# The low halves of the first expert's weight chunks: made by VectorE instead of GpSimd during attention

### What is the reference?

```python
# attention, twice: 32 packs per head look at 576 keys, then 576 queries look at the packs
def sm_attn(qq, kk, vv):
    s = scale * qq @ kk.T            # per batch (8) and head (8), head_dim 64
    a = exp(s - max(s)); a = a / (sum(a) + 1e-9)
    return a @ vv
p_packed = sm_attn(p, k, v)
out = sm_attn(q, p_packed, p_packed)
x = out.transpose(0, 2, 1, 3).reshape(4608, 512)

# mixture of 8 experts, one per token (D 512, F 1024)
logits = x @ w_gate; e = argmax(logits); gate = softmax(logits)[e]
x = gate * (relu(x @ w1[e]) @ w2[e])

# dense layer (512 -> 2048 -> 512)
r = relu(x @ w_in)
out = (s * r * r + b) @ w_out        # all float32
```

### What does the change do?

GpSimd's `round_low` goes. VectorE's own `round_low`, which stood behind the attention loop, is defined ahead of it, and is also called in the loop for chunks 0 to 6, in iterations 2, 4, ... 14, behind the sum of the first softmax (`sum_keys`) and ahead of `sum_packs`. It waits for the high half of the same chunk, which ScalarE writes in the same iteration.

```diff
@@ GpSimd
-            def round_low(n):
-                pool.wait_ge(hi_done, n + 1)
-                nc.gpsimd.tensor_tensor(part(0, 1, n * CH, CH), raw[n % 2][:], part(0, 0, n * CH, CH), ALU.subtract).then_inc(conv, 1)
-
...
                 sum_logits(b)
                 if b >= 1:
                     scatter(b - 1, J // 2)
-                if b < EARLY - 1:
-                    round_low(b)
@@ VectorE
+            def round_low(n):
+                dve.wait_ge(hi_done, n + 1)
+                dve.wait_ge(conv, n)
+                at = n // NCH * WBUF
+                nc.vector.tensor_tensor(part(at, 1, n % NCH * CH, CH), raw[n % 2][:], part(at, 0, n % NCH * CH, CH), ALU.subtract).then_inc(conv, 1)
+
...
                 if it < UNITS:
                     sum_keys(it)
+                if it >= 2 and it % 2 == 0 and it // 2 < EARLY:
+                    round_low(it // 2 - 1)
                 if 2 <= it <= UNITS + 1:
                     sum_packs(it - 2)
                     out_logits(it - 2)
```

More of the change, by code:

```diff
@@ L1139, in _ @@
             nc.vector.tensor_scalar(w_off[:], e_i[:], float(WBUF), None, ALU.mult).then_inc(tables, 1)
[L1141 to L1145, removed]
             round_low(EARLY - 1)
```

### What does the profiler show before the change?

How to read it: one execution, slowest core, us unless ns; L and a number is a source line. 1 busy time by engine, 2 the same in 40 slices (tenths; PEclk the granted TensorE clock), 3 DMA queues, 4 the chain that set the end, 5 groups by cost and what they waited for, 6 DMA issues and landing times.

```text
span 1579.7 us, 24276 instructions
## 1 busy us (share of the span) xinstructions
PE 1471.8 (93%) x8664; PEld 1181.3 (75%) x8665; DVE 486.1 (31%) x777; ACT 469.3 (30%) x793; POOL 408.8 (26%) x268
## 2 busy tenths in 40 slices
PE   7878429999999999995999999999999999999998
PEld 5555328888888888884788888888888888888886
DVE  4767831111111111111423232232323223232322
ACT  6555212222222222222223232232222223222222
POOL 0344557275383675303700000000000000000000
PEclk9888659999999999998999999999999999999999
DMA  9878464242242342212201000010100001000000
GB/s 275 245 222 237 127 201 145 73 146 99 94 146 69 124 146 94 99 34 89 72 14 41 14 34 13 13 40 7 40 13 33 13 13 40 7 33 0 27 0 27
DMA packets 51917, 124.75 MB, mean 79 GB/s; under 512 B 8224, under 2 KB 14368, under 8 KB 50720
## 3 DMA queue, kind: packets, MB, share of 16 engines
q1 hardware_dynamic: 31904, 83.13, 16.3%
q10 hardware_dynamic: 14016, 22.10, 4.1%
q0 software_dynamic: 5952, 18.88, 3.8%
HBM read 90.76 MB, written 33.33 MB: 79 GB/s over the span
## 4 chain that ended last, share of the span: by engine, by line
PE 91%; DVE 4%; issue 2%; DMA 1%; ACT 1%; SPq 0%; POOL 0%; DVEq 0%; ACTq 0%; POOLq 0%
PE psum L647 18%; PE psum L649 18%; PE psum L648 18%; PE psum L727 9%; PE psum L728 8%; PE psum L729 8%; PE psum L486 2%; PE psum L691 2%; PE psum L715 1%; PE psum L656 1%; PE psum L592 1%; PE psum L550 1%; PE psum L529 1%; DMA weights_raw<-in_moe_w_dram 1%; DVE x_rows L1068 1%
## 5 line engine op out<-in xcount | busy, mean ns | idle before, releaser
L1193 DVE SCALAR_TENSOR_TENSOR s_r_r<-r_relu,s_col 128x512 f32<-128x512 f32 x144 | 113.0, 785 | 452.0 <-ACT r_relu L938 452.0
L647 PE MATMUL psum<-weights_split,gT_hi 128*128 128x512 f32 x576 | 229.8, 399 | 1.9 <-DVE gT_lo L1195 1.9
L727 PE MATMUL psum<-yT_hi,weights_split 128*128 128x512 f32 x576 | 228.2, 396 | 1.4 <-issue 1.4
L728 PE MATMUL psum<-yT_lo,weights_split 128*128 128x512 f32 x576 | 228.3, 396 | 0.0
L729 PE MATMUL psum<-yT_hi,weights_split 128*128 128x512 f32 x576 | 228.1, 396 | 0.0
L648 PE MATMUL psum<-weights_split,gT_hi 128*128 128x512 f32 x576 | 227.3, 395 | 0.0
L649 PE MATMUL psum<-weights_split,gT_lo 128*128 128x512 f32 x576 | 227.2, 394 | 0.0
L938 ACT ACTIVATE r_relu<-psum 128x512 f32<-128x512 f32 x144 | 86.4, 600 | 463.9 <-PE psum L729 463.9
L389 POOL TENSOR_TENSOR weights_split<-weights_raw,one 128x1024 fp32r<-128x1024 f32 x70 | 134.7, 1924 | 263.9 <-PE psum L649 247.5
L450 POOL DMA_INDIRECT y_gathered<-y_by_slot,tpos x36 | 34.4, 956 | 579.2 <-PE psum L715 577.2
L391 POOL TENSOR_TENSOR weights_split<-weights_raw,weights_split 128x1024 fp32r<-128x1024 f32 x70 | 169.2, 2417 | 5.5
(11 more groups left out here) (142 smaller groups left out, 1800.4 us busy)
## 6 DMA issues: line engine op xcount, KB each, us to landing
weights_raw<-in_moe_w_dram SPq DMA_DIRECT2D x64, 512.0 KB, 3.4
x_slot<-x_by_expert ACTq DMA_DIRECT2D x40, 256.0 KB, 2.6
y_by_slot<-y_slot ACTq DMA_DIRECT2D x40, 256.0 KB, 2.0
k_sb<-in_k_dram SPq DMA_DIRECT2D x16, 576.0 KB, 6.4
q_sb<-in_q_dram SPq DMA_DIRECT2D x16, 576.0 KB, 6.5
v_sb<-in_v_dram SPq DMA_DIRECT2D x48, 192.0 KB, 5.4
out_dram<-out_sb SPq DMA_DIRECT2D x9, 1024.0 KB, 3.8
weights_raw<-in_moe_w_in_dram SPq DMA_DIRECT2D x8, 512.0 KB, 3.6
```

Of the source, the lines that this page charges most:

```text
L647: nc.tensor.matmul(dst, lhs[0][:, col:col + P], rhs[0], start=first_, stop=False)
L727: nc.tensor.matmul(ps[:, HFB + f % 2, :], w[0], yT[0][:, k_, :], start=(k_ == 0), stop=False)
L728: nc.tensor.matmul(ps[:, HFB + f % 2, :], w[0], yT[1][:, k_, :], start=False, stop=False)
L1193: nc.vector.scalar_tensor_tensor(sq[par][:], rel[:], s_col[:], rel[:], ALU.mult, ALU.mult).then_inc(sq_done, 1)
```

### How fast was the old version?

| | before |
|---|---|
| median of 3 runs | 1583.5 us (1577.95 to 1586.36) |
| the profiled execution's own time | 1581.47 us |
| its span in the trace | 1579.7 us |
| TensorE busy | 1471.8 us (93%) |
| VectorE busy | 486.1 us (31%) |
| ScalarE busy | 469.3 us (30%) |
| GpSimd busy | 408.8 us (26%) |
| TensorE busy from 100 to 180 us | 63.25 us of 80 |
| VectorE busy from 100 to 180 us | 63.29 us of 80 |
| granted TensorE clock from 20 to 100, and 100 to 180 us | 0.88, 0.80 |

### What did the forecast say?

In attention no single engine was taken as full; the chain of waits between TensorE and VectorE bounds it. Hold-ups removed less added VectorE work gave about 3.7 us, plus 1 us for clock: 1583.5 - 4.7, about 1579 us, range 1569 to 1587.

### Did it help?

New time over old: 0.9973, so close to no change.

The changed kernel takes 1579.83 us (median of 20 runs, 1575.37 to 1585.35) against 1583.68 us before (20 runs, 1577.95 to 1591.67). The ratio is 0.9973, with a 95% interval from 0.9963 to 0.9983: some 4 us faster (2.7 to 5.9 us by the interval), which is under half a per cent and clear of noise.

A forecast was written before the change was run, and what follows sets the result against it.

The forecast's parts named there:

- the three hold-ups on the chain: Attention: GpSimd's low half shuts VectorE out of small operations at 135.9 us, 158 us and last; removal gives 2.1, 0.8, 2.4 us.
- the hold-ups before 120 us: Early attention: DMA engines 80% busy and TensorE has gaps no engine explains, so nothing was counted there.
- VectorE's own work: Attention: seven added subtractions of 1.23 us, 8.6 us in all; about half counted as path in affected stretches, about 0.8 us twice.
- The strongest case against: Attention: VectorE waits for ScalarE's high half in all seven iterations, outputs come 1.5 us later each; about 1588 us, no separate chance.
- The clock: Attention: a chain with fewer gaps may keep TensorE's granted clock, 0.80, higher for some microseconds; 1 us added.
- The rival: Experiments' theory B, not in the prediction: hold-ups cost nothing, gain comes from chunk buffers freed earlier for loads; no chance given.

### Why was the prediction right?

The forecast was 1579 us, a gain of 4.7 us, with no change beyond half a per cent as the likeliest case. Measured were 1579.83 us and a gain of 3.9 us.

**The main cause.** While GpSimd's subtraction of 128x1024 elements ran, 2.4 us, VectorE could not finish the small operations that choose the experts, 96x48 elements with both operands in SBUF. In GpSimd's order the subtraction stood behind the sum of a batch's gate logits and three transfers to DRAM, and VectorE came to the choice of expert for the same batch at about that time (in the trace before the sum ends at 110.82 us, the comparison starts at 114.19 us and the subtraction at 114.36 us). So they met in six of eight batches: an operation of 0.20 us took up to 2.62 us, 10.6 us in excess over attention. With the subtraction gone from GpSimd the comparison takes 0.20 us in every batch. Four runs bear it out, against 1583.8 to 1584.5 us for the kernel before on their chips. With GpSimd's operation replaced by a fill that reads nothing, and nothing added to VectorE, the kernel took 1580.05 us. With the subtraction left on GpSimd but moved to where VectorE reads PSUM, 1579.85 us. With a subtraction put back on GpSimd at the old place beside VectorE's, 1584.19 us, so the gain was gone. With GpSimd's operation doubled, 1590.15 us, 6.4 us above the kernel before.

The Trainium skill, "SBUF — State Buffer", section "Who interferes with whom", says that a VectorE instruction with two SBUF inputs contends with a GpSimd instruction that reads SBUF, and not with one that only writes it. The traces agree on both halves: held for 2.14 us beside a 1.90 us subtraction, 0.20 us beside a 0.96 us fill.

**What removing the hold-ups is worth.** The prediction took the three hold-ups on the chain at 2.4, 2.1 and 0.8 us, 5.3 us in all, and counted nothing for those before 120 us. With the hold-ups away and no work added to VectorE the kernel gained 4.0 us (subtraction moved) and 4.5 us (fill). So 10.6 us of excess gave about 4 us, and the 12.7 us more with GpSimd's operation doubled gave 6.4 us more: four to five tenths of each held microsecond, with some 2 us of noise on either gain. The 5.3 us were of the right size, by the medians about 1 us too large; whether the hold-ups before 120 us are worth nothing, as assumed, was not tried.

**What VectorE's own work costs.** The prediction charged 1.6 us for it, twice 0.8 us, meant as half of a subtraction in each of two stretches (half of 1.23 us is 0.6 us, so the working itself was rough). The runs point to nearly nothing: the changed kernel (1579.83 us) stands level with the two that add nothing to VectorE (1579.85 and 1580.05 us), and with the subtraction on VectorE doubled the time was 1581.25 us against 1580.74 us for the changed kernel on the same chip, 0.5 us for 8.6 us of work, where half of it would be 4 us. This term was put too high, though with noise of about 2 us the runs do not exclude 1.6 us. The chain of waits of the changed kernel does pass through it:

```profile
144.29 1.22 DVE weights_split L1016
145.63 0.31 DVE r L1054
145.97 0.35 DVE head_logits L1060
146.32 0.88 DVE x_rows L1067
```

but a place on the chain is not a price: where it is doubled and the time stays, another wait must end nearly as late (which one was not looked up). The strongest case against, that VectorE waits for ScalarE's high half every time and ends at 1588 us, did not come, for the trace after has such waits in two iterations only, 1.4 us in all, and the second trace of the changed kernel in three, 2.3 us in all.

**The clock.** 1 us was added for a higher granted clock. Two traces of the changed kernel show 0.84 and 0.79 from 100 to 180 us, around the 0.80 of before, so no run supports that term. The forecast gain was thus 5.3 less 1.6 plus 1.0 us, and the runs show about 4 to 4.5 us for the first, nearly nothing for the second and nothing for the third: the mechanism was right, but that the sum came within 0.8 us of the measured 3.9 us is partly luck, since the last two terms nearly offset each other.

**The rival.** The change also frees each chunk's buffer earlier, and the queue that loads weights waits less for it. The waits of that queue, first in the kernel before (us in total, times, longest):

```profile
SPq L295 <- POOL weights_split L382: 41.4, 7, 18.3
```

and after:

```profile
SPq L295 <- DVE weights_split L1016: 8.2, 1, 8.2
```

33 us less waiting, and worth nothing that these runs can tell: with buffers freed as early (8.4 us of such waits) but VectorE held again the time was 1584.19 us, and with buffers freed at about the old place (32.9 us in six waits) but nothing held, 1580.05 us.

**What came of it.** The same hold-up stood behind attention, on the way to the first expert's matmuls, where GpSimd splits the next expert's weights. With GpSimd told to wait for the routing, four operations went from 7.70 to 1.38 us and the kernel to 1573.89 us, 6.9 us below the changed kernel on the same chip (1580.74 us), more than the change itself brought (3.9 us). With that, an earlier first low half of the experts' rows, and the subtraction left on GpSimd at the place where VectorE reads PSUM, the kernel took 1571.37 us, the median of six runs.

### What carries over to other kernels?

A VectorE operation that takes several times what its shape takes elsewhere, and ends when a GpSimd operation ends (here 2.62 us instead of 0.20 us), is very likely held by it, and no list of waits shows this: it counts as busy. The remedy need not be to move the work: beside the same subtraction VectorE's reductions (0.76 us), transposes (0.76 us) and reads of PSUM (0.35 and 0.94 us) kept their usual lengths. Price an addition to the chain by doubling it (here 0.5 us for 8.6 us more), since being on the chain says only that nothing else ended later.

### What did the runs show of the hardware?

A held VectorE operation did not get in between two GpSimd operations in a row: it waited 4.16 us for both, with 1.90 and 2.35 us. In the records the held operation begins even ahead of the one that holds it (136.35 against 136.52 us), so starts in the trace do not tell which was first.

A GpSimd fill that reads nothing, of 128x7168 elements, did hold a VectorE operation with a scalar operand and one tensor, for 6.74 us instead of 0.73 us, and the addition of a constant to 96x48 elements took 1.70 us beside GpSimd's weight splitting and 0.18 us without it. The comparisons with two operands in SBUF, which ran beside the later fills, were not held.

TensorE stood still for 1.3 to 4.4 us four or five times in the attention of the kernel before and of both traces of the changed kernel, with nothing in the trace to wait for. In the second trace of the changed kernel the chain shows one such gap in the middle of a group of matmuls:

```profile
145.15 0.79 PE psum L598 x44
145.95 4.43 issue
150.38 0.42 PE psum L598 x4
```

The five longest add to 16.6 us in the first trace of the changed kernel and to 12.6 us in the one before. What they are was not tried. Between these two traces their sums differ by 4.0 us, as much as the change is worth.
